# Two safety flags, with most gates moved beside the first group's attention

## The edit

The gates fall into five batches instead of six. Only the first two (chunks 0 to 2) and the total of those chunks stand ahead of the first flag. The other three gate batches run inside the three steps of the first group's attention, their bounding on GpSimd; a second total and a second flag cover chunks 3 to 11, and every engine branches on it after that attention. Totals are wide matmuls against ones, 32 rows for each chunk, and the chunks' decay factors come from each prefix sum. Chunks 0 to 2 use other PSUM banks for prefix sums and for y. Two of eight w_in splits stay in the attention stage; the other six and the w_out splits alternate in the 16 steps of the first group, and the gate weights move to its step 1. In later groups y and x share a step, the state update of the next chunk takes the step after, choice and place come at steps 2 and 5 instead of 3 and 6. The loads are reordered.

```diff
-GATES = [(0, 1), (1, 3), (3, 6), (6, 9), (9, 11), (11, 12)]
+GATES = [(0, 1), (1, 3), (3, 6), (6, 9), (9, 12)]
+FIRST = 2
 INITS, ZEROS = 4, 2
-CHOICE, PLACE = 3, 6
+CHOICE, PLACE = 2, 5
...
 def prologue_schedule():
 
-    out = []
-    for k, (a, b) in enumerate(GATES):
-        out.append(("gate", k))
-        out += [("total", T) for T in range(a, b)]
-    return out + [("flag",), ("pre", 0), ("gate_weights",)]
+    return [("gate", 0), ("gate", 1), ("pre", 0), ("total", 0), ("flag", 0), ("mix", 0)]
+
+
+def first_schedule():
+
+    out = [("grow", 0)]
+    for T in range(TG):
+        out.append(("scores", T))
+        if T + 1 < TG:
+            out += [("pre", T + 1), ("grow", T + 1), ("mix", T + 1)]
+        out += [("gate", FIRST + T), ("state", T, 0), ("y", T), ("x", T)]
+        if T:
+            out.append(("w_in", T - 1))
+    return out + [("total", 1), ("flag", 1), ("pre", TG), ("mix", TG), ("state", TG, 0)]
 
 
 def body_schedule():
 
-    out = []
-    split_in = [("w_in", i) for i in range(SPLITS)]
-    out.append(("grow", 0))
-    for T in range(TG):
-        out += [("scores", T), ("pre", T + 1), ("grow", T + 1), ("state", T, 0), ("y", T)]
-        out += [split_in.pop(0) for _ in range(2)]
-        out.append(("x", T))
-        if T < TG - 1:
-            out.append(split_in.pop(0))
-    assert not split_in
-    out.append(("w_out", 0))
-
+    out = [("grow", TG)]
+    states = TG + 1
     places, routing = 0, []
     for n in range(NG * NF1 + LAG):
         g, i = divmod(n, NF1)
         if g < NG - 1 and 1 <= i <= 4 * TG:
             T, part = (g + 1) * TG + (i - 1) // 4, (i - 1) % 4
             if part == 0 and T + 1 < NT:
...
-                out += [("pre", T + 1), ("grow", T + 1)]
+                out += [("pre", T + 1), ("grow", T + 1), ("mix", T + 1)]
             elif part == 1:
                 out.append(("scores", T))
             elif part == 2:
-                out += [("state", T, places), ("y", T)]
-            elif part == 3:
-                out.append(("x", T))
+                out += [("y", T), ("x", T)]
+            elif part == 3 and T + 1 < NT:
+                out.append(("state", T + 1, places))
+                states = T + 2
         last = n >= LAG and (n - LAG) % NF1 == NF1 - 1
         if last:
             out.append(("x2_vec", (n - LAG) // NF1))
         if n <= NG * NF1:
             out.append(("up", n))
+        if n == 1:
+            out.append(("gate_weights",))
         if n >= LAG:
             out.append(("down", n - LAG))
-        if g == 0 and i % 2 == 0 and i // 2 + 1 < SPLITS:
-            out.append(("w_out", i // 2 + 1))
+        if g == 0 and i % 2 == 0 and i // 2 + 2 < SPLITS:
+            out.append(("w_in", i // 2 + 2))
+        elif g == 0 and i % 2:
+            out.append(("w_out", i // 2))
         if last:
             out.append(("x2_act", (n - LAG) // NF1))
         if 0 < g < NG and i == CHOICE:
             out.append(("choice", g - 1))
         if 0 < g < NG and i == PLACE:
-            out.append(("place", g - 1, min((g + 1) * TG + PLACE // 4, NT)))
+            out.append(("place", g - 1, states))
             places += 1
...
         def pre_bank(T):
 
-            return (b3[:], b4[:]) if T <= TG else (A0, A1)
+            return (A0, A1) if T >= TG else [(b3[:], b4[:]), (b0, b1)][T % 2]
+
+        def y_bank(T):
+            return A0 if T >= TG else b2
...
             load_f(0)
+            sp.dma_start(cst[:], consts[:, 0:CONST_FIRST]).then_inc(s_cst, 16)
             load_f(1)
-            sp.dma_start(cst[:], consts[:, 0:CONST_FIRST]).then_inc(s_cst, 16)
-            for k in range(2, len(GATES)):
+            load_qkv(0)
+            for k in range(FIRST, len(GATES)):
                 load_f(k)
-            load_qkv(0)
+            load_qkv(1)
+            load_w_in(0)
+            load_qkv(2)
             sp.dma_start(w_gate_s[:], w_gate.rearrange("(c p) n -> p c n", p=P)).then_inc(s_wg, 16)
             sp.dma_start(w_turned[:], w_out_t.rearrange("(c p) f -> p c f", p=P)).then_inc(s_wt, 16)
-            load_qkv(1)
-            fq = F1 // 4
-            for i in range(4):
-                sp.dma_start(w_in_raw[:].rearrange("p (c f) -> p c f", c=KC)[:, :, i * fq:(i + 1) * fq],
-                             w_in.rearrange("(c p) f -> p c f", p=P)[:, :, i * fq:(i + 1) * fq]).then_inc(s_win[i], 16)
-            load_qkv(2)
-            fh = NF1 // 2
-            for i in range(2):
-                sp.dma_start(w_out_raw[:, i * fh:(i + 1) * fh, 0:DM],
-                             w_out.rearrange("(c p) n -> p c n", p=P)[:, i * fh:(i + 1) * fh]).then_inc(s_wout[i], 16)
+            load_w_in(1)
             load_qkv(3)
+            load_w_out(0)
+            load_w_in(2)
+            load_w_in(3)
+            load_w_out(1)
             load_qkv(4)
...
+                if item[0] == "gate":
+                    k = item[1]
+                    a, b = GATES[k]
+                    pool.wait_ge(s_f[k], 16)
+                    pool.wait_ge(s_nl, k - 1)
+                    x = fb[:, k % 2, 0:(b - a) * DM].rearrange("p (t n) -> p t n", t=b - a)
+                    nc.gpsimd.tensor_scalar(x, nl[:, a:b, 0:DM], -Y_MAX, None, ALU.max).then_inc(s_fbp, 1)
+                elif item[0] == "up" and item[1] < NG * NF1:
...
+                ends = up_to.rearrange("p (a t) -> p a t", a=PAIRS)[:, :, P - 1]
+                nc.scalar.activation(pc[:, T * PAIRS:(T + 1) * PAIRS], ends, ACT.Exp, scale=-1.0).then_inc(s_pc, 1)
+
+            def mix(T):
...
+            def find_flag(i):
+                if i == 0:
+                    dve.wait_ge(s_pad, 3)
+                    dve.wait_ge(s_cst, 16)
+                dve.wait_ge(s_lc, i + 1)
+                sums = acc[:, 0:2, :] if i else acc[:, 0, 0:DM]
+                vec.reduce_max(tmx[:, i:i + 1], sums, axis=AX.XY if i else AX.X).then_inc(s_mx, 1)
+                dve.wait_ge(s_mt, i + 1)
+                vec.reduce_max(tm1[:, i:i + 1], b2[0:1, DM:DM + P], axis=AX.X).then_inc(s_m1, 1)
+                dve.wait_ge(s_m1, i + 1)
+                vec.tensor_scalar(flag[:, i:i + 1], tm1[:, i:i + 1], SAFE, None, ALU.is_gt).then_inc(s_flag, 1)
+
+            def mix(T):
...
+            def total(i, unsafe):
+
+                pe.wait_ge(s_nl, (FIRST, len(GATES))[i])
+                ones = c_("ones", 0, PIECE)
+                if i == 0:
+                    for q in range(QUARTERS):
+                        last = mm(b0[q * PIECE:(q + 1) * PIECE, 0:DM], ones, nl[:, min(q, TG - 1), 0:DM], start=True,
+                                  stop=True)
+                else:
+                    sums_read(2, unsafe)
+                    for r in range(2):
+                        for q in range(QUARTERS):
+                            mm(acc[q * PIECE:(q + 1) * PIECE, r, 0:DM], ones, nl[:, TG + QUARTERS * r + q, 0:DM],
+                               start=True, stop=True)
+                        for q in range(QUARTERS):
+                            part = min(q, KC - 1) * P
+                            last = mm(acc[q * PIECE:(q + 1) * PIECE, r, DM:DM + P], ones, nl[:, NT - 1, part:part + P],
+                                      start=True, stop=True)
+                last.then_inc(s_lc, 1)
...
+                pe.wait_ge(s_nl, gate_of(T) + 1)
+                if T == 1:
+                    pe.wait_ge(s_mx, 1)
+                elif T == 2:
+                    sums_read(1, unsafe)
+                elif T == TG:
+                    pe.wait_ge(s_am, TG)
+                elif T:
                     sums_read(T, unsafe)
-                if T > TG:
                     pe.wait_ge(s_xt, T - 1)
                     pe.wait_ge(s_am, T - 1)
...
+                if 0 < T < TG:
+                    pe.wait_ge(s_xt, T)
...
-                    pe.wait_ge(s_wl, f // 2 + 1)
+                    pe.wait_ge(s_wil, f // 2 + 1)
...
             with pe.If(unsafe == 0):
-                run(BODY + TAIL, False)
+                run(OPENING, False)
+                pe.wait_ge(s_flag, 2)
+                unsafe = pe.value_load(flag[0:1, 1:2], min_val=0, max_val=1)
+                with pe.If(unsafe == 0):
+                    run(BODY + TAIL, False)
+                with pe.Else():
+                    run(BODY + TAIL, True, TG)
             with pe.Else():
-                run(BODY + TAIL, True)
```

More of the change, by code:

```diff
@@ L204, in build @@
         lg = sb("lg", [P, TG, E])
-        tmx = sb("tmx", [P, 1])
-        tm1 = sb("tm1", [1, 1])
-        flag = sb("flag", [1, 1], I32)
+        tmx = sb("tmx", [P, 2])
+        tm1 = sb("tm1", [1, 2])
+        flag = sb("flag", [1, 2], I32)
         rt = sb("rt", [P, 6, TG, E])
@@ L237, in build @@
         a_at = [room[0]]
+        wog = sb("wog", [P, P * QUARTERS], at=[a_at[0] - 4 * P * QUARTERS])
+        assert P * QUARTERS <= 2 * GN
         w_in_raw = sb("w_in_raw", [P, KC * F1], at=[out_at[0] - 4 * KC * F1])
@@ L315, in build @@
         s_zero, s_init = sem("out_zeroed"), sem("slots_cleared")
```

(152 more changed lines are left out.)

17 lines of the change are left out of this document (5 added, 12 removed).

## What the kernel has to compute

```python
# q, k, v, f_logit: (2, 8, 768, 48); gated linear attention
f = 1.0 / (1.0 + np.exp(-f_logit))
for t in range(S):
    state = f[:, :, t, :, None] * state + np.einsum('bhd,bhe->bhde', k[:, :, t], v[:, :, t])
    y[:, :, t] = np.einsum('bhd,bhde->bhe', q[:, :, t], state)
x = y.transpose(0, 2, 1, 3).reshape(1536, 384)
# first network: w_in (384, 2048), w_out (2048, 384)
h = x @ w_in
sp = np.where(h > 20.0, h, np.log1p(np.exp(np.minimum(h, 20.0))))
x = (h * np.tanh(sp)) @ w_out
# second network: 8 experts (384 x 1024 and 1024 x 384), top 1, at most 384 tokens each
expert = argmax(x @ w_gate)
out = gate_w * (np.maximum(x @ w1[expert], 0) @ w2[expert])
```

## Where the time went without the edit

| what | value |
|---|---|
| time, median of 3 runs | 502.33 us (501.95 to 503.18) |
| profiled execution: its own time | 505.17 us |
| profiled execution: span | 503.3 us |
| TensorE matmul (PE) busy | 443.5 us, 88% |
| VectorE (DVE) busy | 332.6 us, 66% |
| ScalarE (ACT) busy | 244.8 us, 49% |
| GpSimd (POOL) busy | 125.1 us, 25% |
| mean granted TensorE clock | 0.959 of full speed |
| moved by DMA | 68.01 MB, mean 135 GB/s |

### Its profile

The page is one execution under the profiler, slowest core; times in us unless marked ns, Lnnn a source line. Parts: engine busy times, 40 slices in busy tenths (PEclk is TensorE's granted clock), DMA queues, the critical chain, the costliest instruction groups (busy, mean ns, idle before and its releaser), DMA issues.

```text
span 503.3 us, 9209 instructions
## 1 busy us (share of the span) xinstructions
PE 443.5 (88%) x3591; PEld 415.5 (83%) x3591; DVE 332.6 (66%) x658; ACT 244.8 (49%) x475; POOL 125.1 (25%) x109
## 2 busy tenths in 40 slices
PE   2878689999987999987999999932999999999993
PEld 2736479999977999877999999922999999999993
DVE  4437877777777566776466788761678777867830
ACT  5425456556554546553446667630634734553420
POOL 0000023224221433211533356421021122022112
PEclk9987989999999999998999999985899999999998
DMA  8958757740021230120006001007385685667200
GB/s 293 410 207 317 242 182 234 230 131 8 0 91 59 64 106 1 26 64 2 33 24 244 1 1 48 0 5 269 124 284 171 218 296 182 242 213 249 73 31 28
DMA packets 31493, 68.01 MB, mean 135 GB/s; under 512 B 2628, under 2 KB 22108, under 8 KB 31056
## 3 DMA queue, kind: packets, MB, share of 16 engines
q1 hardware_dynamic: 29136, 62.57, 36.7%
q0 software_dynamic: 2304, 4.74, 2.5%
HBM read 55.47 MB, written 14.19 MB: 138 GB/s over the span
## 4 chain that ended last, share of the span: by engine, by line
PE 75%; DMA 9%; DVE 7%; issue 4%; ACT 2%; POOL 0%; POOLq 0%; SPq 0%; DVEq 0%; ACTq 0%
PE acc L1192 19%; PE bank L1174 18%; DMA xs<-dispatched 7%; PE acc L1237 7%; PE bank L1237 7%; PE bank L1224 4%; PE bankA L1224 4%; PE bankA L1151 3%; PE bankA L1092 3%; PE bankA L1075 2%; PE acc L1056 2%; PE bankA L1174 2%; PE bankA L1077 1%; PE bank L1127 1%; PE acc L1204 1%
## 5 line engine op out<-in xcount | busy, mean ns | idle before, releaser
L468 POOL TENSOR_SCALAR mu<-mu 128x384 f32<-128x384 f32 x64 | 78.5, 1227 | 230.1 <-ACT mu L558 230.0
L820 DVE TENSOR_TENSOR g_raw<-mh,ml 128x384 f32<-128x384 f32 x64 | 35.7, 558 | 65.7 <-ACT ml L566 65.5
L1174 PE MATMUL bank<-xT_hi,w_in_hi 128*128 128x384 f32 x177 | 64.0, 362 | 2.8 <-DVE xT_lo L794 2.6
L1192 PE MATMUL acc<-w_out_hi,g_hi 128*128 128x392 f32 x192 | 65.7, 342 | 0.7 <-DVE g_lo L833 0.5
L910 DVE TENSOR_TENSOR w_lo<-stage,w_hi 128x768 fp32r<-128x768 f32 x64 | 59.7, 953 | 8.6 <-ACT w_hi L575 8.6
L1192 PE MATMUL acc<-w_out_hi,g_lo 128*128 128x392 f32 x192 | 65.2, 340 | 0.0
L1192 PE MATMUL acc<-w_out_lo,g_hi 128*128 128x392 f32 x192 | 65.2, 340 | 0.0
L558 ACT ACTIVATE mu<-bank 128x384 f32<-128x384 f32 x59 | 28.9, 490 | 65.3 <-PE bank L1174 65.3
L487 POOL DMA_INDIRECT out<-xa,tok x24 | 28.5, 1188 | 128.9 <-DVE xa L941 112.6
L1174 PE MATMUL bank<-xT_hi,w_in_lo 128*128 128x384 f32 x177 | 59.7, 337 | 0.0
L1174 PE MATMUL bank<-xT_lo,w_in_hi 128*128 128x384 f32 x177 | 59.6, 337 | 0.0
(11 more groups left out here) (144 smaller groups left out, 1050.9 us busy)
## 6 DMA issues: line engine op xcount, KB each, us to landing
stage<-in_moe_w SPq DMA_DIRECT2D x16, 1536.0 KB, 7.7
qkk<-in_qk SPq DMA_DIRECT2D x12, 704.0 KB, 4.1
dispatched<-far SPq DMA_DIRECT2D x4, 1158.0 KB, 8.8
xs<-dispatched SPq DMA_DIRECT2D x8, 579.0 KB, 7.7
vt<-in_v SPq DMA_DIRECT2D x12, 384.0 KB, 3.6
w_turned<-in_moe_w_out_turned SPq DMA_DIRECT2D x1, 3072.0 KB, 16.0
w_in_raw<-in_moe_w_in SPq DMA_DIRECT2D x4, 768.0 KB, 17.8
w_out_raw<-in_moe_w_out SPq DMA_DIRECT2D x2, 1536.0 KB, 10.2
```

Of the source, the lines that this page charges most:

```text
L468: nc.gpsimd.tensor_scalar(mu[:, n % 2], mu[:, n % 2], E20, None, ALU.min).then_inc(s_um, 1)
L820: vec.tensor_tensor(g_raw[:, (n - 1) % GR], mh[:, (n - 1) % 2], ml[:, (n - 1) % 2], ALU.mult).then_inc(s_g, 1)
L1174: last = mm(mlp_bank(n)[:, 0:GN], w[a][:, c, f * P:(f + 1) * P], xT[g % 2][b][:, c], start=(c == 0 and a == b), stop=(c == KC - 1 and a == 1))
L1192: last = mm(acc_bank[j][:, 0:WO], gT[a][:, n % GR, j * P:(j + 1) * P], w[b][:, f], start=(f == 0 and a == b), stop=(f == NF1 - 1 and a == 1))
```

## Timing with the edit

Run time went down by 2.4%.

| kernel | median, us | against before |
|---|---|---|
| before | 502.75 (501.95 to 504.83) | 1 |
| changed | 491.04 (490.71 to 491.68) | 0.9762 [0.973, 0.9794] |

The account below looks back on a forecast made before the run. Bound until the first hidden block (60.84 us) by a serial chain of gates, totals, flag, gate weights and three attention chunks, then by nearly full TensorE; 502.3 - 12 - 7, about 483 us, range 474 to 491.

Parts of the forecast that it names:

- 12 us of earlier start: First hidden block near 42 us instead of 60.84, 18 to 19 us earlier, less what the first group pays back.
- 7 us around the routing of finished groups: Later groups, twice each: TensorE's 2.9 us wait for the placement vanishes, about half of 1.7 us around the choice goes.
- First scores at about 15 us: Before the first attention scores: two gates, a pre and four wide totals ahead of the flag, 18 us earlier than 33.41.
- 27 us for the attention stage: First scores to first hidden block: 27.4 us before, kept at 27; sheds six w_in splits, takes three gates, second total, flag.
- 7 us paid back in the first group: First group: gate weights with copy and transposes about 5 us; VectorE splits and late fifth-chunk q and k 2 us together.
- The strongest way to the other side: First group stretched over 25 us by reordered loads and crowded VectorE, ending about 507 us; chance of slower 0.04.
- 19 and 7 us: Gains claimed: first hidden block 18 to 19 us earlier, and some 7 us from later groups' placement and choice waits.

## Looking back

### Why the prediction was right on the direction and too high on the gain

The forecast was 483 us, from 12 us of earlier start and 7 us around the routing of finished groups. The kernel took 491.04 us, at the upper end of the range of 474 to 491. The larger term failed: of the 12 us, 2.0 were left when the second group began, since the first hidden block started 8.7 us later than forecast and a late load took about 5 us more. That the total came this near is partly luck, since the routing gave 10.9 us instead of 7. Below, "up n" is the first product of step n; there are 16 steps to a group.

The main cause of the 11.7 us is the order of the steps in the second and third group. TensorE's two waits, for the placement before a state update (5.8 us in all) and for an x behind the choice (3.3 us in all), are gone from the trace, and those two groups of 16 steps are 4.1 and 6.8 us shorter. The kernel before with these steps alone took 492.77 us, ratio 0.980; the changed kernel with only these steps put back took 504.71 us, ratio 1.0028. So the flags, the moved gates and the new loads and splits, taken alone, gain nothing in the median.

Point by point:

- **The stalls around the routing, forecast 7 us: right in mechanism, too small in size.** They gave 4.1 + 6.8 = 10.9 us. The forecast kept half of the wait behind the choice; all of it went, since x now comes two steps ahead of the prefix sum that waits for it. That is 9.1 us; the rest is in the third group, where TensorE's own busy time fell from 67.70 to 65.52 us. One state update of 16 matmuls (0.88 us at full clock) now lies outside that stretch, and its granted clock, which was 0.98 with the stalls in it, is 1.00 without them: before, it had stood at 0.54 to 0.60 for about 3 us behind the wait for the placement.
- **First scores at about 15 us: they came at 20.02 us.** Two pieces of the 5 us can be read off. The bounding of the second gate's logits started at 7.87 us instead of 5.32; the constants now go ahead of these logits, but that this order is the cause is not shown, and over the four other runs with the same first loads the bounding started between 6.32 and 8.01 us. And VectorE's product for q took 3.18 us instead of 0.69, because it stood still while GpSimd bounded the next gates: with that bounding left out the product took 0.69 us, and the first scores came 1.65 us earlier than in the same kernel with it.
- **27 us for the attention stage: it took 30.64.** The y of the third chunk was done at about 42.6 us, and up 0 started 8.1 us later, behind the second total, its maximum, the flag and the fourth chunk's prefix sums and state. Before, that tail was about 2.7 us long. By one run, about 2.5 us of the stage are that state update, which the forecast for it doesn't name: with the order of the later steps put back, which takes it out of this tail, the stage took 28.17 us. So up 0 came at 50.66 us and not near 42. Of these 8.7 us, 5.0 are the late first scores and 3.6 this stage.
- **7 us paid back in the first group: it was 8.2, but mostly for another reason than the one given.** The lead went from 10.2 us at up 0 to 2.0 at up 16. I put 5 us on the gate weights, and 2 on the splits and a late fifth chunk together. But the queue of loads had stood for 14 us behind the third chunk's load, which waits for a buffer; the fifth chunk's q and k landed at 59.96 us, and VectorE waited 3.7 us for them with the network's first product behind them. With the fifth chunk's loads issued earlier the lead went only from 10.5 to 7.6 us, so everything but the late chunk cost 2.8 us, and the late chunk itself about 5 us; that kernel took 485.10 us. The lateness had been named, and sized by nothing: the number of bytes ahead of the chunk could be counted, and so could the loads that stood behind one that has to wait.
- **The strongest way to the other side**, reordered loads and a crowded VectorE that stretch the first group by 25 us, was half right: the loads did it, by a fifth of that. (By the forecast's own terms, 19 and 7 us, 25 us of stretch end at about 501 us; its 507 needs some 31.) VectorE, busy 47.0 of 58.4 us between up 2 and up 16, held nothing up there: TensorE was busy for 58.42 of 58.43 us.

Added up from the trace: 10.2 at up 0, minus 8.2, plus 10.9, plus 0.5 in the last group and the experts, is the 13.4 us between the two spans.

One thing stays open: what the early start adds to the steps. By the medians it is about 2 us (492.77 against 491.04), but the two intervals overlap. By the traces the changed kernel leads the one with the steps alone by 1.9 us at up 16 and still at up 48, but by only 0.4 at the end: the stretch behind up 48, with nearly the same work in every kernel here, took between 228.7 and 230.9 us in the seven traces. Without the steps the early start adds nothing to the median.

### What to carry to other kernels

A start that is moved forward pays only as far as the loads it meets come earlier too; here two other orders of the loads gave 4.6 and 5.9 us more. List the loads in the order of their queue, mark those that wait for a buffer, and look at what stands behind each of them. A serial little block (a placement, a choice) between two steps of a full engine is best paid by giving its consumer a step or two more; here that was worth 11 us for a few lines of schedule. When work is handed to GpSimd, check the durations of VectorE's two-input operations beside it, not only GpSimd's own slack; here leaving GpSimd's three operations out took the kernel from 485.10 to 481.76 us.

### What the runs showed of the hardware

**VectorE can stand still for GpSimd.** GpSimd's bounding of 128x1152 elements took 3.1 us each time. VectorE's products of two SBUF operands that fell beside it took 3.18 us (at 15.62 us) and 1.54 us (at 31.68 us) instead of 0.69, and ended 0.3 us after GpSimd had ended. A VectorE operation with one operand in PSUM, which began at 30.49 us beside the same kind of GpSimd operation, took its usual 0.68 us. The Trainium skill, page "SBUF — State Buffer", section "SBUF: two separate sides", says that the two engines share one pair of ports as "an exclusive lock, not a bandwidth split", and that a VectorE operation with two SBUF inputs takes part in it against a GpSimd operation that reads SBUF. This case's traces agree: the bounding reads SBUF, and the product took 3.18 us with it and 0.69 us without.

**A load can hold the queue that issues it.** Behind the standstill of the changed kernel, from 23.46 to 34.8 us, issuing one load took the queue 0.33 to 0.49 us, and 0.77 us for the choice's weights; then it took 9.22 us for two quarters of w_in (7.72 and 1.46) and, a little later, 4.86 us for the fifth chunk's q and k, while the DMA engines were full at 370 GB/s. That the full transfers were what held the queue is not shown by a run of its own. Both the queue's wait for a buffer and these long issues pushed back all later loads.

**TensorE's clock fell after some waits and not after others.** In the kernel before, TensorE stood idle for 2.92 us ahead of a state update in the second group and again in the third (start, busy, ..., idle before it):

```profile
162.87 0.88 PE L1127 MATMUL bank<-vt,kh 128*64 128x96 f32 x16 [2.92 <-issue]
...
236.81 1.55 PE L1127 MATMUL bank<-vt,kh 128*64 128x96 f32 x16 [2.92 <-issue]
```

After the first the granted clock was 1.00 (2.4 GHz) from 163 to 166 us, after the second 0.60 from 236 to 238 us and 0.54 from 238 to 240, mostly its lower level of 1.2 GHz. What tells the two apart no run here shows.
